# SyncE's load order in the attention stage: keys of pair n+1, values of pair n, queries of pair n+1

## The chip, the core and the metric

The kernel runs on one core of a Trainium2 chip. The core has five engines with instruction queues of their own: TensorE (PE, matmuls into PSUM; PEld is its weight load), VectorE (DVE), ScalarE (ACT), GpSimd (POOL) and SyncE (SP), which here only issues DMA transfers. An engine works through its queue in order; what it waits for on other engines or on a transfer is a semaphore. The metric is the device time of one execution in microseconds (us); lower is better.

## What is computed

Three stages follow each other: a gated delta-rule attention, and two mixing and MLP layers. The change lies in the first, whose state runs over time:

```
k_n = k / (norm(k, axis=-1) + 1e-06)
for t in range(S):
    y[:, :, t] = einsum('bhd,bhde->bhe', q[:, :, t], state)
    v_old = einsum('bhde,bhd->bhe', state, k_n[:, :, t])
    state = state + beta_t * einsum('bhd,bhe->bhde', k_n[:, :, t], v[:, :, t] - v_old)
...
u = x + mixed(x); x = u + relu(u @ w_ch1) @ w_ch2        (two layers, different mixing)
```

with batch 4, 8 heads, sequence 768, head dimension 48, and MLPs from 384 to 1536 and back.

## The kernel before

The sequence is cut into 6 chunks of 128 steps. With 4 batch entries that makes 24 units of all 8 heads; two batch entries are worked on together as g = 0 and 1, so there are NPAIR = 12 pairs of units. Pairs 0 and 1 are the first chunk, where the state is still zero.

For each pair the kernel normalises the keys, forms the Gram matrix of keys with keys and queries, inverts a triangular system in six levels (z_part and merge, x_part), solves for the values twice (the second time for the residual), writes the output and updates the state. Each engine has a function body(s), called for s = -2 to 10, in which steps of several pairs are written out by hand next to each other: in body(s) the outputs and updates of pair s-1, the higher levels of pair s, the first levels of pair s+1, and the norms and the key transposes of pair s+2.

The steps that the prediction names:

- GpSimd: `low` (L657) writes r_lo, the low part of the values to be solved for, once per g for the first and once for the second solve; `squares` (L610) writes k_sq from the raw keys; `gated_keys` (L646) writes kb, after the update matmuls of the pair before; `normalise` (L621) writes kn from the raw keys and the inverse norms. In body(s) the second `low` of pair s-1 for g = 1 stands directly ahead of squares(s+2), then follow gated_keys(s+1) and normalise(s+2).
- VectorE: `merge` (L855) after each level; `square_sums` (L955) adds up k_sq; `one_over_norms` (L962, L964); `first` (L928), a masked copy of n_h into x1; `new_state` (L896) adds the update to the state; `gram` (L913) writes nr; `right` (L865) and `residual` (L872) work on the values. In body(s) square_sums(s+2) stands between merge(s, 5, 0) and first(s+1, 0), and new_state and the two merges of level 6 follow.
- ScalarE: `root` (L1213) takes the square root of the sums, between the two output copies (L1171) of pair s-1; `keys` (L1187) evacuates the transposed keys into kq_t.
- TensorE: `z_part` (L1432), `x_part` (L1452), `output` (L1508, L1512), `update` (L1538), `old_values` (L1469), `keys` (L1555, the transposes of kn), `gram` (L1572).
- SyncE: `load_keys(pair)` waits for s_kn, that is for kn of the pair before, since the raw keys have one buffer; `load_queries(pair)` waits from pair 3 on for the output matmuls of pair - 3 (three buffers kq_t); `load_values(pair)` waits from pair 2 on for the second r_lo of pair - 2 (two buffers v_in). Each issues two transfers, one per g.

SyncE's queue is in the order of its program, and a wait in it holds all transfers behind it. The loads of pairs 0 and 1, of constants and of the rest of the start come first; then the loop over pairs that the change rewrites; then the weights of the later stages.

Of the kernel before, what the change touches and what calls it, by code (L numbers as in the profile page):

```python
# [22 lines left out]
NPAIR = NC * B // 2  # L23
# [70 lines left out]
def mirror_u(sp, mem):  # L94
    u, u_mem, half = mem["U"], mem["u_mem"], S // 2
    sp.dma_start(u_mem[0:1], u[half:half + 1]).then_inc(mem["s_spill"], 16)
    sp.dma_start(by_columns(u_mem[1:half], 2), by_columns(u[S - 1:half:-1], 2)).then_inc(mem["s_spill"], 16)
# [99 lines left out]
def network(nc, ctx, x_sb, q_t, q_mid, k, v, beta, cst, mem, weights, side):  # L197
# [185 lines left out]
    def hop_count(c, n):  # L383

        return 6 * c - min(c, 2) - max(0, c - NPAIR + 2) + n - (c < 2)
# [117 lines left out]
    with nc.Block() as block:  # L503

        @block.sync
        def _(sp):
            def load_keys(pair):
                if pair > 0:
                    sp.wait_ge(s_kn, pair)
                for g in range(2):  # L510
                    sp.dma_start(k_raw[:, g],
                                 k[2 * (pair % 2) + g, :, C * (pair // 2):C * (pair // 2) + C, :].rearrange("h p d -> p h d")
                                 ).then_inc(s_k, 16)

            def load_queries(pair):
                for g in range(2):
                    if pair >= NQ:
                        sp.wait_ge(s_c[g], hop_count(pair - NQ, 5))
                    sp.dma_start(kq_t[pair % NQ][:, g, :, 1], q_t[2 * (pair % 2) + g, pair // 2]).then_inc(s_q[pair % NQ], 16)

            def load_values(pair):
                for g in range(2):
                    if pair >= 2:
                        sp.wait_ge(s_rlo[g], 2 * pair - 2)
                    sp.dma_start(v_in[pair % 2][:, g],
                                 v[2 * (pair % 2) + g, :, C * (pair // 2):C * (pair // 2) + C, :].rearrange("h p d -> p h d")
                                 ).then_inc(s_v[pair % 2], 16)
# [11 lines left out]
            load_values(1)  # L539
            sp.dma_start(q_row[:].rearrange("p b a -> p (b a)"), q_mid).then_inc(s_q_row, 16)  # L540
            mirror_u(sp, mem)
            for pair in range(2, NPAIR):
                load_keys(pair)
                load_queries(pair)
                load_values(pair)

            def load(what):

# [1216 lines left out]
```

## Time and profile before

| | us |
|---|---|
| three timed runs: median | 1069.28 |
| lowest and highest of these runs | 1068.41, 1070.33 |
| profiled execution, its own time | 1069.15 |
| span of its trace, first to last instruction | 1067.4 |
| TensorE busy | 1017.5 (95%) |
| VectorE busy | 542.9 (51%) |
| ScalarE busy | 398.7 (37%) |
| GpSimd busy | 167.0 (16%) |
| mean granted TensorE clock, share of full speed | 0.997 |

The span is shorter than the execution's own time by what lies around it, 1.75 us. TensorE's busy time includes pipelined matmuls whose ends are modelled, so 95% does not mean that it is at its peak. GpSimd's work lies almost wholly in the first 340 us, which is the attention stage. A line such as L610 is the line of the kernel that issued an instruction.

### The profile page before, as it was taken

The page shows a single profiled execution, that of the slowest core. Times are in us where ns is not written, and L with a number is a line of the kernel's source. Part 1 is how long each engine was busy: PE and PEld are TensorE (multiplying, and loading weights), DVE is VectorE, ACT ScalarE, POOL GpSimd, SP SyncE. Part 2 cuts the span into 40 slices and gives each one's busy share as a digit, 9 for nine tenths or more (in the row PEclk, how much of TensorE's full clock was granted, in tenths as well). Part 3 has the DMA queues.
Part 4 walks back from the last instruction along what each step waited for, and adds up shares of the span by engine and source line. Part 5 has one row for each costly group of instructions (what it writes and reads, how often), then busy time and mean ns, then how long its engine had stood idle before and what let it go on. Part 6 is the DMA issues. An engine that isn't in the chain of part 4 may idle for free.

```text
span 1067.4 us, 25901 instructions
## 1 busy us (share of the span) xinstructions
PE 1017.5 (95%) x11250; PEld 958.4 (90%) x11250; DVE 542.9 (51%) x1075; ACT 398.7 (37%) x762; POOL 167.0 (16%) x216
## 2 busy tenths in 40 slices
PE   4888999999999999999999999999999999999998
PEld 3677888878888899999999999999999999999998
DVE  7778787777876642422222243564344343434222
ACT  4766777766777531321111121242112112211111
POOL 7434444444442200000000000000000000000000
PEclk9999999999999999999999999999999999999999
DMA  5122222221211140200000000120100010010001
GB/s 134 35 52 52 52 53 53 48 47 42 52 39 36 61 123 12 75 1 1 1 1 1 2 1 1 60 90 1 37 8 23 10 36 23 1 38 8 23 24 44
DMA packets 80879, 37.26 MB, mean 35 GB/s; under 512 B 53320, under 2 KB 79744, under 8 KB 80768
## 3 DMA queue, kind: packets, MB, share of 16 engines
q1 hardware_dynamic: 80768, 35.61, 12.5%
q8 instruction: 90, 1.47, 0.6%
q14 instruction: 21, 0.17, 0.1%
HBM read 30.89 MB, written 7.13 MB: 36 GB/s over the span
## 4 chain that ended last, share of the span: by engine, by line
PE 81%; issue 6%; ACT 5%; DVE 5%; POOL 2%; DMA 0%; DVEq 0%; SPq 0%; POOLq 0%; ACTq 0%
PE zb L1315 9%; PE zb L1317 9%; PE zb L1316 9%; PE xb L1315 6%; PE xb L1316 6%; PE xb L1317 6%; PE xb L1452 4%; PE pb L1315 4%; PE pb L1317 4%; PE pb L1316 4%; PE pb L1572 2%; PE cb L1496 2%; PE zb L1432 2%; ACT xi L1146 2%; PE cb L1315 1%
## 5 line engine op out<-in xcount | busy, mean ns | idle before, releaser
L760 DVE SCALAR_TENSOR_TENSOR hid_l<-zb,hid_h 128x384 fp32r<-128x384 f32 x192 | 107.0, 557 | 368.3 <-ACT hid_h L1106 368.1
L1106 ACT ACTIVATE hid_h<-zb 128x384 fp32r<-128x384 f32 x192 | 94.4, 492 | 495.7 <-PE zb L1317 495.7
L1315 PE MATMUL zb<-act_h,w1h 128*128 128x384 f32 x576 | 193.0, 335 | 0.0
L1317 PE MATMUL zb<-act_h,w1l 128*128 128x384 f32 x576 | 192.7, 334 | 0.0
L1316 PE MATMUL zb<-act_l,w1h 128*128 128x384 f32 x576 | 192.4, 334 | 0.0
L1315 PE MATMUL xb<-w2h,hid_h 128*128 128x384 f32 x384 | 133.6, 348 | 0.4
L1316 PE MATMUL xb<-w2l,hid_h 128*128 128x384 f32 x384 | 128.7, 335 | 0.0
L1317 PE MATMUL xb<-w2h,hid_l 128*128 128x384 f32 x384 | 128.6, 335 | 0.0
L855 DVE CAST_PREDICATED zi<-merge_mask,zb 128x512 f16<-128x512 uint8 x144 | 99.4, 700 | 28.2 <-PE zb L1432 27.3
L1315 PEld LDWEIGHTS zb<-act_h,w1h 128*128 128x128 f32 x576 | 108.1, 188 | 0.5
L1316 PEld LDWEIGHTS zb<-act_l,w1h 128*128 128x128 f32 x576 | 108.2, 188 | 0.0
L1317 PEld LDWEIGHTS zb<-act_h,w1l 128*128 128x128 f32 x576 | 108.1, 188 | 0.0
L1146 ACT CAST xi<-xb 128x512 f16<-128x512 f32 x144 | 85.2, 592 | 46.4 <-PE xb L1452 43.4
L913 DVE SCALAR_TENSOR_TENSOR nr<-pb,beta_now,gram_mask 128x256 f32<-128x256 f32 x180 | 74.7, 478 | 28.0 <-PE pb L1572 25.5
L733 POOL CAST a_h<-low_rank 97x127 fp32r<-97x127 f32 (+1 forms) x8 | 2.3, 292 | 536.0 <-DVE low_rank L803 536.0
L1146 ACT CAST xi_t<-xb 128x512 f16<-128x512 f32 x120 | 71.4, 595 | 16.7 <-PE xb L1452 16.7
L1315 PEld LDWEIGHTS xb<-w2h,hid_h 128*128 128x128 f32 x384 | 72.2, 188 | 2.3 <-issue 1.6
L1316 PEld LDWEIGHTS xb<-w2l,hid_h 128*128 128x128 f32 x384 | 72.3, 188 | 0.4
L1317 PEld LDWEIGHTS xb<-w2h,hid_l 128*128 128x128 f32 x384 | 72.1, 188 | 0.0
L1317 PE MATMUL pb<-w2h,hid_l 128*128 128x384 f32 x192 | 64.2, 334 | 0.0
L1315 PE MATMUL pb<-w2h,hid_h 128*128 128x384 f32 x192 | 64.2, 334 | 0.0
L1316 PE MATMUL pb<-w2l,hid_h 128*128 128x384 f32 x192 | 64.1, 334 | 0.0
(202 smaller groups left out, 1765.9 us busy)
## 6 DMA issues: line engine op xcount, KB each, us to landing
stage<-moe_w_ch SPq DMA_DIRECT2D x24, 384.0 KB, 3.3
kq_t<-q_t SPq DMA_DIRECT2D x24, 256.0 KB, 3.2
k_raw<-k SPq DMA_DIRECT2D x24, 192.0 KB, 3.6
v_in<-v SPq DMA_DIRECT2D x24, 192.0 KB, 3.1
y_mem<-x_sb SPq DMA_DIRECT2D x12, 192.0 KB, 7.0
out<-x_sb SPq DMA_DIRECT2D x12, 192.0 KB
out<-y_mem SPq DMA_DIRECT2D x8, 192.0 KB
stage<-c_dft_s SPq DMA_DIRECT2D x3, 385.0 KB, 3.2
```

The lines of the kernel that those rows point to most:

```text
L760: nc.vector.scalar_tensor_tensor(hid_l[:, f % 2], up_b[f % 2][:, 0:HALF], 0.0, hid_h[:, f % 2], ALU.max, ALU.subtract).then_inc(m_hl, 1)
L855: nc.vector.copy_predicated(blocks_all(zi[:, lv - 1, g], 1 << lv, 1), merge_mask[:, lv - 1].rearrange("p (n b) -> p n b", b=1 << lv), zb[g ...
L913: last = nc.vector.scalar_tensor_tensor(nr[c % NQ][:, g, h], gram_bank(c, g, j, n)[:, 256 * u:256 * u + 256], beta_now[:, c % 2, g, h:h + ...
L1106: nc.scalar.activation(hid_h[:, f % 2], up_b[f % 2][:, 0:HALF], ACT.Relu).then_inc(m_hh, 1)
L1146: nc.scalar.copy(blocks_all(dst, 1 << lv, 1 - n), xb[n][:].rearrange("p (n b) -> p n b", b=1 << lv)).then_inc(s_xev[n], 1)
L1315: nc.tensor.matmul(bank, ah, bh, start=start, stop=False)
L1316: nc.tensor.matmul(bank, ah, bl, start=False, stop=False)
L1317: return nc.tensor.matmul(bank, al, bh, start=False, stop=stop)
L1432: last = nc.tensor.matmul(zb[g][:, 64 * u:64 * u + 64], n_t[:, 2 * (c % 2) + g, u], blocks(x[:, u], 1 << lv, 1), start=True, stop=True)
L1452: last = nc.tensor.matmul(xb[n][:, 64 * u:64 * u + 64], a, b, start=True, stop=True)
L1496: last = nc.tensor.matmul(cb[g][lo:lo + DP, DP * h:DP * h + D], nr[c % NQ][:, g, h, lo:lo + DP], x0[:, g, h], start=True, stop=True)
L1572: last = nc.tensor.matmul(gram_bank(c, g, j, n)[:, 256 * u:256 * u + 256], pair[:, 0], pair.rearrange("p a t -> p (a t)"), start=True, sto ...
```

## The change

Two things change in SyncE's program, no others: pair 2 loads its keys and queries in a place of their own, and in the loop from pair 3 on the values of the pair before stand between keys and queries. The values of the last pair come at the end. Conditions, sizes and destinations of all transfers stay as they are, and the queues of the other four engines hold the same instructions in the same order.

```diff
-            for pair in range(2, NPAIR):
+            load_keys(2)
+            load_queries(2)
+            for pair in range(3, NPAIR):
                 load_keys(pair)
+                load_values(pair - 1)
                 load_queries(pair)
-                load_values(pair)
+            load_values(NPAIR - 1)
```

SyncE's queue before, from the values of pair 2 to the values of pair 3 (k_raw are the raw keys, kq_t the queries, v_in the values; s_kn, s_rlo and s_c are counted up by kn, by r_lo and by the matmuls into cb):

```order
L525 DMA v_in0<-v 128x8x48 [waits s_rlo0]
L525 DMA v_in0<-v 128x8x48 [waits s_rlo1]
L511 DMA k_raw<-k 128x8x48 [waits s_kn]
L511 DMA k_raw<-k 128x8x48
L519 DMA kq_t0<-q_t 128x4x128 [waits s_c0]
L519 DMA kq_t0<-q_t 128x4x128 [waits s_c1]
L525 DMA v_in1<-v 128x8x48 [waits s_rlo0]
L525 DMA v_in1<-v 128x8x48 [waits s_rlo1]
```

The same stretch now, from the keys of pair 3 to the values of pair 3:

```order
L511 DMA k_raw<-k 128x8x48 [waits s_kn]
L511 DMA k_raw<-k 128x8x48
L525 DMA v_in0<-v 128x8x48 [waits s_rlo0]
L525 DMA v_in0<-v 128x8x48 [waits s_rlo1]
L519 DMA kq_t0<-q_t 128x4x128 [waits s_c0]
L519 DMA kq_t0<-q_t 128x4x128 [waits s_c1]
L511 DMA k_raw<-k 128x8x48 [waits s_kn]
L511 DMA k_raw<-k 128x8x48
L525 DMA v_in1<-v 128x8x48 [waits s_rlo0]
L525 DMA v_in1<-v 128x8x48 [waits s_rlo1]
```

The keys of pair 3 stood behind the values of pair 2 and stand ahead of them now; the keys of pair 4, too, are now ahead of the values of pair 3. Queries keep their place behind the values of the pair before. This repeats up to pair 11.

## Rows read from the trace of the kernel before

**Rows 1.** List of waits, 0 to 300 us: waiting, releaser, us total, times, longest.

```profile
POOL k_sq L610 <- DMA k_raw<-k: 53.0, 11, 5.7
...
DVE norms L955 <- POOL k_sq L610: 16.0, 10, 3.8
...
PE zb L1432 <- DVE zi L855: 2.1, 7, 0.7
...
PE cb L1538 <- ACT x_sb L1171: 0.9, 2, 0.5
```

**Rows 2.** Timeline of SyncE's queue, turn 7: start us, us, queue, line, transfer, count.

```profile
170.16 4.99 SPq L525 DMA_DIRECT2D v_in<-v  x2
175.19 1.31 SPq L511 DMA_DIRECT2D k_raw<-k  x2
179.26 4.63 SPq L519 DMA_DIRECT2D kq_t<-q_t  x2
```

**Rows 3.** Timeline of GpSimd, turn 7; in brackets the idle time before and its releaser.

```profile
173.84 0.91 POOL L657 TENSOR_TENSOR r_lo<-v_in,r_hi 128x384 bf16<-128x384 f32 x1 [3.71 <-ACT r_hi L1161]
180.23 1.47 POOL L610 TENSOR_TENSOR k_sq<-k_raw 128x768 f32<-128x768 f32 x1 [5.48 <-DMA k_raw<-k]
...
186.34 1.48 POOL L621 TENSOR_TENSOR kn<-k_raw,norms 128x768 f32<-128x768 f32 x1 [0.17 <-POOL kb L646]
```

**Rows 4.** Timeline of VectorE, turn 7.

```profile
173.56 1.66 DVE L913 SCALAR_TENSOR_TENSOR nr<-pb,beta_now,gram_mask 128x256 f32<-128x256 f32 x4 [0.21 <-PE pb L1572]
...
177.18 1.66 DVE L913 SCALAR_TENSOR_TENSOR nr<-pb,beta_now,gram_mask 128x256 f32<-128x256 f32 x4
179.83 0.69 DVE L855 CAST_PREDICATED zi<-merge_mask,zb 128x512 f16<-128x512 uint8 x1 [0.99 <-PE zb L1432]
181.73 0.95 DVE L955 TENSOR_REDUCE norms<-k_sq 128x16 f32<-128x768 f32 x1 [1.21 <-POOL k_sq L610]
...
184.77 1.44 DVE L896 TENSOR_TENSOR state<-state,cb 48x192 f32<-48x192 f32 x4
...
187.93 0.68 DVE L855 CAST_PREDICATED zi<-merge_mask,zb 128x512 f16<-128x512 uint8 x1
```

**Rows 5.** Timeline of TensorE, turn 7.

```profile
183.57 0.92 PE L1538 MATMUL cb<-x,kb 128*48 128x48 f32 x32
...
186.74 0.40 PE L1432 MATMUL zb<-xi,n_t 128*128 128x64 f16 x8
...
188.14 0.41 PE L1432 MATMUL zb<-x,n_t 128*128 128x64 f16 x8
188.76 0.40 PE L1432 MATMUL zb<-x,n_t 128*128 128x64 f16 x8 [0.21 <-DVE zi L855]
189.00 1.07 PE L1555 MATMUL pb<-ident,kn 128*128 128x128 f32 x8
```

**Rows 6.** Timeline of all engines, turn 4, 97 to 103 us.

```profile
97.48 0.95 DVE L955 TENSOR_REDUCE norms<-k_sq 128x16 f32<-128x768 f32 x1 [1.68 <-POOL k_sq L610]
...
98.35 0.73 DVE L928 COPY_PREDICATED x<-first_mask,n_h 128x512 f16<-128x512 uint8 x1
98.47 0.22 ACT L1213 ACTIVATE norms<-norms 128x16 f32<-128x16 f32 x1 [0.70 <-DVE norms L955]
...
99.81 1.47 POOL L646 TENSOR_TENSOR kb<-kn,beta_now 128x768 f32<-128x768 f32 x1 [2.37 <-PE cb L1538]
99.93 1.94 DVE L928 COPY_PREDICATED x<-first_mask,n_h 128x512 f16<-128x512 uint8 x1
...
102.53 0.71 PE L1469 MATMUL cb<-state,kq_t 128*64 128x96 f32 x11 [1.61 <-DVE state L896]
```

**Rows 7.** Timeline of all engines, turn 3, 70 to 79 us.

```profile
70.61 1.96 DVE L928 COPY_PREDICATED x<-first_mask,n_h 128x512 f16<-128x512 uint8 x1
...
74.69 0.41 PE L1452 MATMUL xb<-zi,xi_t 128*128 128x64 f16 x8 [2.13 <-DVE zi L855]
```

**Rows 8.** Table by stretches: span, length, busy PE, PEld, DVE, ACT, POOL, clock, DMA.

```profile
76.20:78.60 2.40, 2.40 (x27) 2.34 (x25) 1.51 (x3) 0.82 (x3) 0.00 (x0) 0.50 0.03 7
```

## The prediction

> **What bounds the kernel now.** I call "turn p" the stretch of the attention stage in which GpSimd squares the raw keys of pair p; in the code it is body(p-2). Turns 3 to 11 are the ones with a load order that changes. I first read the list of waits for the attention stage, then one turn engine by engine.
>
> The list [rows 1] shows GpSimd waiting 53.0 us, 11 times, for the keys (k_sq), and VectorE in turn 16.0 us for the squares. Neither is the end: TensorE's own waits for VectorE are short, so VectorE's 16 us are mostly spent in front of an engine that would not have been ready either. This has to be sized by TensorE's gaps, not by GpSimd's.
>
> Turn 7 shows why the wait exists. SyncE sends the values of pair 6 from 170.16 to 175.15, and the keys of pair 7 only behind them, from 175.19 [rows 2]. The values wait for GpSimd's r_lo, the second of which ends at 173.84 + 0.91 = 174.75; GpSimd's next piece of work is k_sq, which starts at 180.23, 5.48 us later, when the keys are there [rows 3]. The keys' own condition is older: kn of the pair before, which lies in the turn before; in turn 7 itself kn (the condition for the keys of pair 8) ends at 186.34 + 1.48 = 187.82 [rows 3]. So the keys could have been fetched nearly 15 us earlier; they stand behind values that are not needed before the next turn.
>
> VectorE ends its merge at 179.83 + 0.69 = 180.52 and starts the sum of the squares at 181.73, after 1.21 us idle [rows 4]. From there it is dense to the merge at 187.93, which ends at 188.61; TensorE starts its next z_part at 188.76, 0.62 us after the one before it (188.14), while such groups of 8 follow each other at 0.24 us where nothing waits (188.76 to the key transposes at 189.00) [rows 4, 5]. That is 0.38 us of TensorE per turn that hangs on the squares. The rest of TensorE's queue in this turn is work.
>
> **The change part by part.** Nothing is added or removed: the same transfers with the same conditions, in another order on SyncE; the instruction order of the other four engines is untouched.
>
> *Keys first.* After kn at 187.82 the keys of pair 8 go out at once. In turn 7 it took 5.0 us from issue (175.19) to the start of k_sq (180.23) [rows 2, 3]; so they are there at about 193, and GpSimd asks for them after the next r_lo, about 27 us after 174.75, near 202. Spare: 9 us. k_sq then starts right behind r_lo, 5.5 us earlier, and its end (174.75 + 1.47 = 176.2) lies ahead of 180.52. VectorE's 1.21 us wait is gone.
>
> *What is queued behind the keys' wait.* Values of pair n and queries of pair n+1 now stand behind a wait for kn. Their own conditions come later: the values' r_lo is 10 us and more after kn, and the queries went out from 179.26, as soon as the output matmuls were done [rows 2], with nothing but the values in front. They are issued when they were before, the queries with two transfers less ahead. Cost nothing; this cover goes only if kn came 10 us later.
>
> *What is late next in an ordinary turn.* VectorE does not keep its 1.21 us: the state update (184.77) needs the update matmuls (183.57, 0.92 long for two halves, so the first half is there near 184.1) [rows 4, 5]. It moves up 0.6 us, and the merge of 187.93 to about 187.3, for which the z_part of 186.74 is done in time (187.14) [rows 5]. 0.6 is more than the 0.38 that TensorE waits, so the z_part follows at 188.38 and everything behind it moves 0.38 us. kn (187.82) is then still ahead of the key transposes (188.62). TensorE's other gaps stay, as they wait on ScalarE's round trips. The list has this z_part wait 7 times, 2.1 us in all, the longest (0.7) in turn 3 [rows 1]; the other six are turns 4, 5, 7, 8, 10, 11 at about 0.2 us visible, 0.38 start to start. Turns 6 and 9 are not among them, so they stand between 0 and 0.38; since the same work is queued there I take 0.38. Turn 4 is counted apart below, so the ordinary turns give 7 x 0.38 = **2.7 us** (bounds 5 x 0.38 = 1.9, and 3.5, if the update's 0.6 us is felt at one more merge in some turns).
>
> *Turn 4.* Here the late squares do more. VectorE waits 1.68 us for them, then its second masked copy of n_h (L928) starts at 99.93, 0.12 us behind GpSimd's kb (99.81, 1.47 us), and takes 1.94 us, ending 0.59 us after kb; the first such copy, at 98.35 with GpSimd idle, took 0.73 us [rows 6]. The Trainium skill ("SBUF — State Buffer", section "SBUF: two separate sides") has a rule for that: a VectorE operation with two SBUF inputs and a GpSimd operation share a port pair that goes to the one that starts first, for its whole length. The trace agrees with it, 1.94 against 0.73; a result of its own that rule gives for k_sq stands among the rivals. Behind the long copy comes the state update, and TensorE waits 1.61 us for it (L1469 at 102.53) [rows 6]. With k_sq early the copy starts some 1.7 us sooner, near 98.3; kb needs the update matmuls and moves up only by what these gain, 0.4 us, to 99.4: they don't meet. ScalarE's root, too, stood 0.70 us for the norms (98.47), with the output copy behind it for which TensorE's update waits [rows 6]; this wait is listed twice, once each in turns 3 and 4, 0.9 us in all and 0.5 the longest [rows 1]; I put the 0.5 in turn 3. Sum: 1.6 + 0.4 + 0.4 at the z_part = **2.4 us** (lower bound 1.0, if the copy still meets kb).
>
> *Turn 3.* The same, larger. The copy takes 1.96 us (70.61), TensorE waits 2.13 us for the merge behind it (74.69) [rows 7], 0.7 at the z_part and 0.5 at the update [rows 1]. Behind that idle stretch the granted clock is 0.50, the lower of its two levels, from 76.2 to 78.6, 2.40 us in which TensorE was busy throughout [rows 8]; at full clock that work takes 1.2 us. In turn 4 an idle 1.61 us had no such sequel, and nothing that is left in turn 3 is longer than that; so I count the clock as kept. Sum 2.1 + 0.7 + 0.5 + 1.2 = **4.5 us** (3.3 without the clock, 1.2 if the copy still meets kb).
>
> After turn 11 the MLP stages follow on TensorE, which is dense there, and their weight loads are released by the attention stage's own ends; so I expect the whole gain to stay.
>
> **Sum:** 4.5 + 2.4 + 2.7 = 9.6 us. The profiled execution took 1069.15 us (span 1067.4), 0.13 below the median of 1069.28, so either base will do: 1069.15 - 9.6 = **1059.5 us**.
>
> **The rivals.** *Only the ordinary turns gain.* In turns 3 and 4 something else is as late as the squares, for instance kb and kn, which follow the update matmuls, or the copy still meets kb. Then 1.9 to 3.5 from the ordinary turns and 1.2 + 1.0 from these two: about 5 us, 1064. For it: GpSimd's chain from the update over kb and kn to the key transposes is the next to end. Against it: in turn 7 kn is 0.8 us ahead of the moved transposes, and kb itself moves up with the update.
>
> *It is hidden anyway.* VectorE's slack eats the gain: another wait takes the z_part's place, and the time stays within 2 us, 1067 to 1071. For it: TensorE's busy share is so high that the visible waits are tenths. Against it: the waits of turns 3 and 4 are microseconds and name VectorE.
>
> *Slower: the squares now hold VectorE.* k_sq leaves a place where VectorE stood idle for 174.75 to 176.22, where VectorE works (173.56 to 178.84 without a break) [rows 4]. If each k_sq held it for its 1.47 us, as kb held the masked copy, and TensorE felt all of it, nine turns would cost 13.2, net of 9.6 gained: 3.6 slower, 1073. It decides from 0.99 us of hold on, which is the idle time ahead of the merge at 179.83; with that leeway kept the cost is only 9 x 0.48 = 4.3 and 5 us of gain remain. Against it: four nr operations (173.56) took 1.66 us beside GpSimd's r_lo (173.84), and four took 1.66 us at 177.18 with GpSimd idle [rows 3, 4]; these, with one input from PSUM, were not held.
> By the page named above, only operations with two SBUF inputs or in a two-port mode would be held; the rows just given agree with it, and no run here shows the other kind beside k_sq.
>
> **How the numbers follow.** Forecast, 8 to 12.5 us gained: 0.72. Only part of it, 3 to 8 us: 0.14. More than 12.5: 0.04. Hidden: 0.06. Slower: 0.04. What a measurement of this kernel can tell from no change is 0.2%, 2.1 us. So faster 0.90, same 0.06, slower 0.04. The range leaves out the two last cases, what is above 12.5 and the smaller half of the partial gain: 1056.5 to 1063.5.
>
> **What would show it.** In the trace of the changed kernel k_sq follows r_lo without a wait in nine turns, and the sum of squares (L955) follows its merge. Right: both long copies fall to about 0.7 us, the 2.13 and 1.61 us waits and the clock of 0.50 are gone, and the z_part's wait for VectorE is off the list. Wrong: L955 still waits; a copy of 1.9 us remains; SyncE shows values or queries waiting for kn; or nr and merges at the new place of k_sq take longer than before.

## The result and the profile after

| | before | changed |
|---|---|---|
| median of 4 runs | 1069.05 us (1068.41 to 1070.33) | 1060.16 us (1059.35 to 1061.11) |
| ratio, 95% interval | | 0.9916 (0.9899 to 0.9933) |
| profiled execution, its span | 1069.15, 1067.4 us | 1059.85, 1058.1 us |

The changed kernel is faster by 8.9 us by the medians and by 9.3 us between the two profiled executions. The times of all kernels here are those of undisturbed runs; two disturbed ones, 1411.68 us of the kernel before and 5504.45 us of the kernel with the memsets, are left out. The kernel before was timed again beside the experiments, with medians of 1068.57 us (11 runs) and 1068.91 us (18 runs), so half a microsecond between sessions has no meaning. In the changed kernel's profile the line numbers behind the loop over pairs are 3 higher (k_sq is L613, the sum of squares L958, the masked copy L931, the state update L899, the merge L858, kb L649, kn L624, z_part L1435, the key transposes L1558).

The list of waits, 0 to 300 us, answers [rows 1]; columns as there.

```profile
POOL kb L649 <- PE cb L1541: 65.1, 8, 8.5
DVE norms L958 <- POOL k_sq L613: 3.6, 1, 3.6
POOL k_sq L613 <- DMA k_raw<-k: 3.5, 2, 2.2
PE zb L1435 <- DVE zi L858: 1.1, 2, 0.6
```

GpSimd's wait for keys fell from 53.0 us in 11 cases to 3.5 in 2, VectorE's for squares from 16.0 in 10 cases to 3.6 in 1, TensorE's z_part wait from 2.1 in 7 to 1.1 in 2. The two z_part waits that are left are turn 2's (0.40, as long in before) and turn 3's (0.65). TensorE's waits for the state (1.6), the merge (2.1) and ScalarE's copy (0.9) are off the list. What GpSimd saves it does not keep: it now waits 65.1 us for TensorE's update matmuls ahead of kb. That is where an engine off the path should spend its time.

SyncE's own list of waits, over the whole run, shows the same exchange; first before, then after.

```profile
SPq L525 <- POOL r_lo L657: 206.1, 20, 28.9
SPq L511 <- POOL kn L621: 9.6, 2, 7.7
```

```profile
SPq L525 <- POOL r_lo L660: 137.2, 20, 13.6
SPq L519 <- PE cb L1515: 65.9, 18, 4.1
SPq L511 <- POOL kn L624: 60.5, 11, 19.7
```

The queue's waits on these loads add up to much the same (before 206.1 + 9.6 and 52.1 for the queries, after 137.2 + 65.9 + 60.5); what changed is which load bears them. In before, the values' wait (206.1) stood ahead of the keys. Now the keys wait for their own condition (60.5 in 11 cases).

Turn 7 in the changed kernel, first SyncE's timeline (it answers [rows 2]), then GpSimd's [rows 3], VectorE's [rows 4] and TensorE's [rows 5]:

```profile
153.52 1.00 SPq L511 DMA_DIRECT2D k_raw<-k  x2
163.20 4.98 SPq L525 DMA_DIRECT2D v_in<-v  x2
172.30 4.63 SPq L519 DMA_DIRECT2D kq_t<-q_t  x2
180.83 1.00 SPq L511 DMA_DIRECT2D k_raw<-k  x2
```

```profile
166.88 0.91 POOL L660 TENSOR_TENSOR r_lo<-v_in,r_hi 128x384 bf16<-128x384 f32 x1 [3.70 <-ACT r_hi L1164]
167.75 1.47 POOL L613 TENSOR_TENSOR k_sq<-k_raw 128x768 f32<-128x768 f32 x1
177.69 1.48 POOL L649 TENSOR_TENSOR kb<-kn,beta_now 128x768 f32<-128x768 f32 x1 [8.47 <-PE cb L1541]
```

```profile
166.60 1.66 DVE L916 SCALAR_TENSOR_TENSOR nr<-pb,beta_now,gram_mask 128x256 f32<-128x256 f32 x4 [0.21 <-PE pb L1575]
172.87 0.69 DVE L858 CAST_PREDICATED zi<-merge_mask,zb 128x512 f16<-128x512 uint8 x1 [0.99 <-PE zb L1435]
173.47 0.95 DVE L958 TENSOR_REDUCE norms<-k_sq 128x16 f32<-128x768 f32 x1
177.23 1.47 DVE L899 TENSOR_TENSOR state<-state,cb 48x192 f32<-48x192 f32 x4 [0.49 <-PE cb L1541]
```

```profile
181.15 0.65 PE L1435 MATMUL zb<-x,n_t 128*128 128x64 f16 x16
181.64 1.06 PE L1558 MATMUL pb<-ident,kn 128*128 128x128 f32 x8
```

The keys of pair 7 now go out at 153.52, 9.68 us ahead of the values of pair 6 (163.20). k_sq follows r_lo without idle time, and the four nr beside it take 1.66 us, as in [rows 4]. The sum of squares follows its merge with no idle time, where it stood 1.21 us. VectorE then waits 0.49 us for the update matmuls. The two z_parts in front of the key transposes stand in one row of 16: the gap between them is gone.

Turn 3's masked copies and the second of turn 4 (VectorE's timeline), to be held against the 1.94 us of [rows 6] and the 1.96 us of [rows 7], and the table by stretches for 72 to 80 us, which holds the stretch of the lowered clock of [rows 8] (columns as there):

```profile
67.62 0.73 DVE L931 COPY_PREDICATED x<-first_mask,n_h 128x512 f16<-128x512 uint8 x1
69.33 0.69 DVE L931 COPY_PREDICATED x<-first_mask,n_h 128x512 f16<-128x512 uint8 x1
...
94.77 0.69 DVE L931 COPY_PREDICATED x<-first_mask,n_h 128x512 f16<-128x512 uint8 x1
```

```profile
72.00:80.00 8.00, 6.91 (x160) 6.04 (x160) 5.03 (x11) 6.87 (x14) 7.47 (x10) 1.00 0.26 52
```

Both long copies are gone, and with them the idle stretch and the clock of 0.50 behind it; the same stretch of before has a mean of 0.79.

**Where the 9.3 us lie.** The start of the key transposes marks the same place in every turn. From one such start to the next:

| from turn to turn | before, start to start | after, start to start | gained |
|---|---|---|---|
| 2 to 3 | 47.67 to 76.40 | 48.23 to 73.69 | 3.27 |
| 3 to 4 | 76.40 to 106.02 | 73.69 to 99.70 | 3.61 |
| 4 to 11 | 106.02 to 303.79 | 99.70 to 294.48 | 2.99 |
| sum | | | 9.87 |

The seven ordinary turns gained 0.28 to 0.64 us each. The clock of 0.50 came just behind turn 3's transposes (76.2 to 78.6), so about 1.1 us of the second row belong to turn 3 (from the transposes to the first x_part behind them, TensorE took 2.39 us in before, 76.40 to 78.79, and 1.31 in after, 73.69 to 75.00). Turn 2 starts 0.56 us later in the profiled run of after. Its load order is unchanged, and over all ten kernels that were profiled this start lies between 47.67 and 49.31 us with no relation to the load order. The granted clock from 22 to 28 us was 0.72 in before and 0.52 in after (first before, then after):

```profile
22.00:28.00 6.00, 4.20 (x42) 3.61 (x44) 4.29 (x9) 3.80 (x7) 4.40 (x7) 0.72 0.37 66
```

```profile
22.00:28.00 6.00, 4.84 (x42) 4.24 (x44) 4.16 (x8) 3.85 (x7) 4.26 (x7) 0.52 0.38 69
```

9.87 - 0.56 = 9.31, the whole difference of the spans: nothing was given back behind turn 11. By the chain that ended last (part 4 of the page; before, then after), TensorE's share rose at the cost of VectorE's, GpSimd's and of issue:

```profile
PE 81%; issue 6%; ACT 5%; DVE 5%; POOL 2%; DMA 0%; DVEq 0%; SPq 0%; POOLq 0%; ACTq 0%
```

```profile
PE 91%; ACT 5%; DVE 2%; issue 1%; DMA 0%; POOL 0%; DVEq 0%; SPq 0%; ACTq 0%
```

### The profile page after: what moved, and what is told of

It reads as the page before. It is cut to its first block, busy times and chain, and to the rows that moved or that the text cites. A ratio compares the mean times of both kernels' runs of the same rounds, so it can differ in the third digit from the quotient of the medians.

```text
span 1058.1 us, 25901 instructions
## 1 busy us (share of the span) xinstructions
PE 1014.0 (96%) x11250; PEld 956.6 (90%) x11250; DVE 541.3 (51%) x1075; ACT 398.0 (38%) x762; POOL 165.8 (16%) x216
## 3 DMA queue, kind: packets, MB, share of 16 engines
q8 instruction: 90, 1.47, 0.6%
## 4 chain that ended last, share of the span: by engine, by line
PE 91%; ACT 5%; DVE 2%; issue 1%; DMA 0%; POOL 0%; DVEq 0%; SPq 0%; ACTq 0%
PE zb L1318 9%; PE zb L1320 9%; PE zb L1319 9%; PE xb L1318 6%; PE xb L1319 6%; PE xb L1320 6%; PE xb L1455 6%; PE pb L1575 4%; PE pb L1318 4%; PE pb L1320 4%; PE pb L1319 4%; PE zb L1435 3%; PE cb L1499 2%; ACT xi L1149 2%; PE cb L1515 2%; PE cb L1511 2%
## 5 line engine op out<-in xcount | busy, mean ns | idle before, releaser
L858 DVE CAST_PREDICATED zi<-merge_mask,zb 128x512 f16<-128x512 uint8 x144 | 99.5, 700 | 28.4 <-PE zb L1435 27.6
```

Of the source, the lines that this page charges most:

```text
L858: nc.vector.copy_predicated(blocks_all(zi[:, lv - 1, g], 1 << lv, 1), merge_mask[:, lv - 1].rearrange("p (n b) -> p n b", b=1 << lv), zb[g ...
```

## The experiments

The theory: the keys stood behind the values' wait in SyncE's order; nothing else matters, and the gain is the sum of turn 3 (4.5), turn 4 (2.4) and the ordinary turns (2.7). The rivals: that the ordinary turns carry most, that the new place of k_sq costs something at VectorE, or that another part of the new order (where the queries and values stand) does the work.

**One part of the change undone at a time.** Three kernels keep the new order everywhere but in one place.

*Turn 3 alone old:*

```diff
-            for pair in range(3, NPAIR):
+            load_values(2)
+            load_keys(3)
+            load_queries(3)
+            for pair in range(4, NPAIR):
```

> Only the keys of pair 3 stand behind the values of pair 2 again; all later pairs keep the new order. Theory (the gain is uneven: turn 3 is worth 4.5 us with its clock, turn 4 2.4, each ordinary turn 0.38): 1060.2 + 4.5 = about 1064.7; in the trace turn 3 shows VectorE's second masked copy near 1.9 us behind kb, TensorE waits about 2 us for the merge, and the granted clock falls to 0.5 behind that; no other turn shows a wait for k_sq. Rival (an even gain: 8.9 us over nine turns, 1.0 each): 1061.2.

Measured: 1064.42 us (1063.92 to 1064.71), ratio to before 0.9958 (0.9945 to 0.9971): 4.3 us above the changed kernel. VectorE's timeline in turns 3 and 4, one line of TensorE's list of waits, and the clock from 76 to 79 us:

```profile
71.68 1.95 DVE L934 COPY_PREDICATED x<-first_mask,n_h 128x512 f16<-128x512 uint8 x1
...
99.30 0.69 DVE L934 COPY_PREDICATED x<-first_mask,n_h 128x512 f16<-128x512 uint8 x1
```

```profile
PE xb L1458 <- DVE zi L861: 2.1, 1, 2.1
```

```profile
76.00:79.00 3.00, 2.74 (x31) 2.61 (x29) 2.77 (x5) 1.49 (x3) 0.49 (x1) 0.50 0.66 131
```

The late load alone brings back the whole set: the long copy, 2.1 us of idle TensorE, and behind it the lower clock. Turn 3's term is shown, its clock with it: 4.3 us by the medians, and 4.23 in the trace (3.14 from turn 2's transposes to turn 3's, 1.09 behind them), for a forecast of 4.5.

*Turn 4 alone old:*

```diff
-            for pair in range(3, NPAIR):
+            load_keys(3)
+            load_values(2)
+            load_queries(3)
+            load_values(3)
+            load_keys(4)
+            load_queries(4)
+            for pair in range(5, NPAIR):
```

> Only the keys of pair 4 stand behind the values of pair 3 again. Theory (turn 4 is worth 2.4 us): about 1062.6, with the long masked copy and TensorE's wait of about 1.6 us for the state in turn 4 alone, and no fall of the clock behind it. Rival (even gain): 1061.2.

Measured: 1061.70 us (1059.73 to 1063.3), ratio 0.993 (0.9903 to 0.9957): 1.5 us above the changed kernel, but this median says little. The four runs lie on both sides of it, two at 1059.73 and 1060.80, as short as the changed kernel's, and two at 1062.61 and 1063.30, at what was expected. The trace is of the run of 1060.80; in it turn 4 lost 0.72 us (26.73 us from transposes to transposes, 26.01 in the changed kernel). All engines, turn 4, 93 to 98 us:

```profile
93.29 0.95 DVE L964 TENSOR_REDUCE norms<-k_sq 128x16 f32<-128x768 f32 x1 [0.89 <-POOL k_sq L619]
95.75 0.68 DVE L937 COPY_PREDICATED x<-first_mask,n_h 128x512 f16<-128x512 uint8 x1
95.86 1.87 POOL L655 TENSOR_TENSOR kb<-kn,beta_now 128x768 f32<-128x768 f32 x1 [2.61 <-PE cb L1547]
```

VectorE waits for the squares again, but 0.89 us instead of 1.68 [rows 6]. So the copy starts 0.11 us ahead of kb, where in before it started 0.12 us behind it. This time the copy keeps its 0.68 us, and kb takes 1.87 instead of 1.47. Turn 4's large term thus hangs on which of the two is first, by a tenth of a microsecond. That the two longer runs are those in which kb came first would fit, but no trace of them was kept. That in before it was turn 3's lateness that put them in the bad order is argued, not shown. Why the wait came out 0.8 us shorter with the same transfers in front is open; the trace shows only that the two key transfers went out in 1.20 us instead of 2.41.

*Turns 5 to 11 old:*

```diff
-            for pair in range(3, NPAIR):
+            for pair in range(3, 5):
...
-            load_values(NPAIR - 1)
+            load_values(4)
+            for pair in range(5, NPAIR):
+                load_keys(pair)
+                load_queries(pair)
+                load_values(pair)
```

> Turns 3 and 4 have the new order, turns 5 to 11 the old one. Theory (0.38 us in each of seven ordinary turns): loses 2.7 to 3.0, so about 1063; VectorE waits 1.1 to 1.5 us for the squares in seven turns again, TensorE only 0.2 visible in most. Rival (even gain, seven ninths of it): 1067.

Measured: 1062.61 us (1062.07 to 1063.03), ratio 0.9939 (0.9916 to 0.9962): 2.45 us above the changed kernel, for a term of 2.7. Two lines of the list of waits, 0 to 300 us:

```profile
POOL k_sq L617 <- DMA k_raw<-k: 41.2, 9, 5.5
PE zb L1439 <- DVE zi L862: 1.2, 3, 0.6
```

GpSimd waits 41.2 us for keys again. In the trace turns 5 to 11 lost 1.93 us against the changed kernel (0.16 to 0.47 each); another 0.58 lies in turn 4, which has the new order here, so it is no part of the term. The 0.2 us that were expected at the z_part in most turns show only in turn 5 (the other two waits of the list are turns 2 and 3); in turn 7 there is no listed wait, but from the z_parts to the transposes it takes 0.79 us, where the changed kernel takes 0.49. The rival that the ordinary turns carry most falls.

**Is it the order of the keys, or something else in the new order?** Two kernels free the keys in other ways.

*Values last* (keys, queries, values):

```diff
-                load_values(pair - 1)
                 load_queries(pair)
+                load_values(pair - 1)
```

> New order, but queries of pair n+1 ahead of the values of pair n: keys, queries, values. Theory (only the keys' place ahead of the values matters; values and queries are both early enough anyway): 1060.2 within 1 us. Rival (the values' own place is part of the gain, or values now come late behind the wait for the output matmuls): over 2 us slower than the changed kernel, with VectorE's first correction of the values (right) waiting for a transfer.

Measured: 1060.26 us (1059.62 to 1061.38), ratio 0.992 (0.9892 to 0.9948), the changed kernel's time within 0.1 us. Where queries and values stand among themselves makes no difference that these runs can tell.

*The old order with a third buffer for the values*, so that the values of pair n wait for r_lo of pair n-3 and hold nobody up (k_sq moves into a part of x_sb that is still unused then, to make room; the other lines that choose a values' buffer by pair % 2 take pair % 3):

```diff
-    v_in = last_of(2, "v_in", [C, 2, H, D], F32)
+    v_in = last_of(3, "v_in", [C, 2, H, D], F32)
...
-                    if pair >= 2:
-                        sp.wait_ge(s_rlo[g], 2 * pair - 2)
-                    sp.dma_start(v_in[pair % 2][:, g],
+                    if pair >= 3:
+                        sp.wait_ge(s_rlo[g], 2 * pair - 4)
+                    sp.dma_start(v_in[pair % 3][:, g],
```

> The old order (keys, queries, values), but a third buffer for the values, so that the values of pair n wait for r_lo of pair n-3, one turn earlier (k_sq gives its room and lies in a part of x_sb that is still unused). Theory (the loss was the values' wait at the head of the queue, not the order of transfers as such): the keys go out early again and the time is that of the changed kernel, 1060.2 within 1.5 us; GpSimd's waits for keys fall from 53 us to a few. Rival (it is the order or the company of the transfers): it stays near 1069, with k_sq still waiting.

Measured: 1060.11 us (1059.56 to 1060.36), ratio 0.9913 (0.9896 to 0.993). One line of the list of waits, and SyncE's timeline:

```profile
POOL x_sb L611 <- DMA k_raw<-k: 3.5, 2, 2.3
```

```profile
150.16 1.25 SPq L526 DMA_DIRECT2D v_in<-v  x2
154.02 0.99 SPq L512 DMA_DIRECT2D k_raw<-k  x2
```

The values go out ahead of the keys, as in before, but without a wait of their own; GpSimd's wait for keys (k_sq is written to x_sb here) is as short as in the changed kernel, and the gain is the same. This is the cleanest evidence that it was the wait at the head of the queue and not the order as such; k_sq's new place adds nothing on top of the new order (the kernel with the memsets below has both, at 1059.99 us), and in the old order it was not run alone. The third buffer costs SBUF, where the reordering costs nothing.

**Does k_sq at its new place hold VectorE?** Two kernels put more GpSimd work behind each k_sq from turn 3 on, one that reads SBUF and one that only writes it (both use the k_sq place of the kernel above; their work goes into a spare tile).

```diff
+                if c > 2:
+                    for n in range(5):
...
+                        nc.gpsimd.tensor_tensor(spare[:], k_raw[:], k_raw[:], ALU.mult).then_inc(s_more, 1)
```

> The changed kernel with five more GpSimd multiplications of the size of k_sq behind each k_sq from turn 3 on, from the raw keys into a spare tile, so that GpSimd is busy while VectorE does its nr, merges and both masked copies. Theory (only the masked copies, with two inputs in SBUF, are held by a GpSimd operation that reads SBUF): the copies rise from 0.7 to 1 to 2 us, nr and merges stay at 1.66 for four and 0.69, and the time rises by 3 to 18 us, to 1063 to 1078. Rival (k_sq beside VectorE's other work costs VectorE, too): nr or merges get longer as well. Second rival (nothing is held): 1060.

Measured: 1067.69 us (1066.91 to 1069.34), ratio 0.999 (0.998 to 1.0001): 7.5 us above the changed kernel. GpSimd's and VectorE's timelines in turn 7:

```profile
173.39 8.01 POOL L621 TENSOR_TENSOR spare<-k_raw 128x768 f32<-128x768 f32 x5
181.91 1.72 POOL L657 TENSOR_TENSOR kb<-kn,beta_now 128x768 f32<-128x768 f32 x1 [0.51 <-PE cb L1549]
```

```profile
174.44 1.66 DVE L924 SCALAR_TENSOR_TENSOR nr<-pb,beta_now,gram_mask 128x256 f32<-128x256 f32 x4
...
178.56 1.55 DVE L939 COPY_PREDICATED x<-first_mask,n_h 128x512 f16<-128x512 uint8 x1
...
180.60 0.83 DVE L973 TENSOR_SCALAR norms<-norms 128x16 f32<-128x16 f32 x1
```

In this turn kb still waits for TensorE (0.51), so GpSimd is not late itself. The nr, with an input in PSUM, keep their 1.66 us for four. The masked copy takes 1.55 instead of 0.7 and the small operation on norms 0.83 instead of 0.17: 1.5 us of hold. The ordinary turn from 158.54 to 186.44 is 27.90 us long, against 27.31 in the changed kernel (154.33 to 181.64): 0.59 lost of 1.5 held, and the other turns from 5 on lost 0.57 to 0.59. Turns 3 and 4 lost more, 1.76 and 1.64 us. There the second copy took 1.90, in turn 3 TensorE stood 1.6 us for the merge behind it, and kb started right behind the multiplications with no wait for TensorE; there GpSimd may itself be late, and this run does not divide the two. The second kernel:

```diff
+                if c > 2:
+                    for n in range(9):
...
+                        nc.gpsimd.memset(spare[:], 0.0).then_inc(s_more, 1)
```

> The same with nine memsets of the spare tile, which take about the same stretch of GpSimd but read nothing. Theory (it is the reading that collides): copies at 0.7, time as the changed kernel, 1060.2 within 1.5. Rival (any busy GpSimd holds the copies, or delays kb): copies above 1 us and 1063 or more.

Measured: 1059.99 us (1059.87 to 1060.86, three runs), ratio 0.9915 (0.9894 to 0.9936): no difference from the changed kernel. The same two timelines, turn 7:

```profile
170.20 7.11 POOL L621 MEMSET spare<- 128x768 f32 x9
```

```profile
175.38 0.73 DVE L939 COPY_PREDICATED x<-first_mask,n_h 128x512 f16<-128x512 uint8 x1
...
176.72 0.63 DVE L973 TENSOR_SCALAR norms<-norms 128x16 f32<-128x16 f32 x1
```

7.11 us of memsets leave the copy at 0.73 and the time where it was. So a busy GpSimd does not hold the copy by itself; the multiplications, which read SBUF, do (the two kernels also differ in the kind of instruction). And one k_sq in its new place, beside nr and merges, holds nothing: the long operations show up only where the extra work reaches the copies and the norms.

**Could the long copy have been avoided in the old order?** In the old kernel, the masked copy of the second half is put ahead of the reciprocal of the norms, so that it starts before kb:

```diff
-                one_over_norms(s + 2)
                 first(s + 1, 1)
+                one_over_norms(s + 2)
```

> The kernel before, with the old load order, and one swap on VectorE: the second masked copy (first) ahead of the two small operations on the norms. The copy then starts 0.4 us sooner, ahead of kb in turns 3 and 4. Theory (the hold behind kb is a part of what the late keys cost in these turns): both copies fall to 0.7, TensorE's waits of 2.1 and 1.6 us get 1.0 to 1.3 shorter each, and the clock may stay up: 2 to 4 us faster than before, 1065 to 1067. Rival (the copies are long for another reason, or kb is then held and costs the same): 1069 within 1 us.

Measured: 1072.21 us (1069.13 to 1074.02), ratio 1.0028 (1.0015 to 1.0041): slower than before, where both theories expected 1070 at most. VectorE's and GpSimd's timelines in turn 3:

```profile
71.89 0.73 DVE L928 COPY_PREDICATED x<-first_mask,n_h 128x512 f16<-128x512 uint8 x1
72.53 1.43 DVE L962 TENSOR_SCALAR norms<-norms 128x16 f32<-128x16 f32 x1
```

```profile
72.15 1.77 POOL L646 TENSOR_TENSOR kb<-kn,beta_now 128x768 f32<-128x768 f32 x1 [2.37 <-PE cb L1538]
74.33 1.48 POOL L621 TENSOR_TENSOR kn<-k_raw,norms 128x768 f32<-128x768 f32 x1 [0.40 <-DVE norms L964]
```

The copy is short, as meant. But the hold has moved on to the next operation that kb can hold: the scaling of the norms, 16 numbers per partition, took 1.43 us instead of 0.17, and ended with kb. TensorE waits 2.12 us for the merge behind it, as long as in before. The same 1.43 to 1.44 us stand in turn 4 and in turn 5. In turn 5 the kernel before had no held operation at all, and it lasted 29.44 us from transposes to transposes here, 27.65 there. Also kn now waits 0.40 us for the norms. So avoiding one meeting with kb made a third turn meet it. Of the profiled run's 2.5 us over before, 1.6 lie ahead of turn 2, at a clock of 0.50 from 24 to 30 us, and 0.9 in turns 3 to 11: turn 5 lost 1.79, turns 3 and 4 together gained 0.70. How much of the 3 us in the medians comes from the start is left open.

## Why the prediction was right

**The sum.** 9.6 us were forecast, 9.3 came between the profiles and 8.9 by the medians.

| term | forecast | between the profiles | undone alone, medians | undone alone, its turns in the trace |
|---|---|---|---|---|
| turn 3 with its clock | 4.5 | 4.4 (3.27 + about 1.1) | 4.3 | 4.23 |
| turn 4 | 2.4 | 2.5 (3.61 - about 1.1) | 1.5 | 0.72 |
| turns 5 to 11 | 2.7 | 2.99 | 2.45 | 1.93 |

Undone alone, the three come to less than the 8.9 of the whole, above all because of turn 4.

**Keys early enough.** The keys of pair 7 went out 14.2 us ahead of their k_sq (153.52 to 167.75), where 5.0 had been enough in before: 9 us to spare, as forecast. They go out right after kn, too; in turn 7 kn ended at 179.33 + 1.48 = 180.81 and the keys of pair 8 went out at 180.83:

```profile
179.33 1.48 POOL L624 TENSOR_TENSOR kn<-k_raw,norms 128x768 f32<-128x768 f32 x1 [0.17 <-POOL kb L649]
```

**Nothing queued behind them suffers.** Values and queries were issued when their own conditions came: in turn 7 the queries went out 9.34 us ahead of the next key transposes (172.30 to 181.64; before 9.74, from 179.26 to 189.00 [rows 2, 5]), and the values of pair 6 18.44 us ahead (before 18.84). Swapping the two (values last) moved nothing.

**What is late next.** As forecast, VectorE runs into the update matmuls (0.49 us at the state update), and in the ordinary turns the z_part's wait is gone all the same.

**Sized by TensorE's gaps, not by the waits that shrank.** GpSimd's wait fell by 49.5 us and VectorE's by 12.4; the time fell by 9. This was the choice that made the sum come out.

**What was off.** Four places.
- Turn 3's z_part wait (0.7) was counted as gone. It stayed, at 0.65:

```profile
73.45 0.40 PE L1435 MATMUL zb<-x,n_t 128*128 128x64 f16 x8 [0.65 <-DVE zi L858]
```

  In that turn VectorE is busy without a break from 66.15 to this merge (72.64 + 0.67 = 73.31); its own work is the limit there, and the squares were long done (61.69 + 1.47). The list of waits names the last releaser, not what made it late. So one of the four terms of turn 3's 4.5 was worth nothing, and that the turn still came to 4.4 is partly luck. Measured from start to start on TensorE, the stop at the merge was worth 2.29 us (z_part to x_part 2.53 in before, 72.16 to 74.69, and 0.24 in after), for 2.1 forecast, and the one at the update 0.75 (1.61, 68.67 to 70.28, against 0.86), for 0.5: the visible waits understated these two stops by 0.44 us together, which made up for most of the z_part's 0.7.
- The reading of the list's seven z_part waits was wrong by one: the seven of 0 to 300 us are turns 2, 3, 4, 5, 7, 8 and 10. Turn 2's 0.40 is no part of the change, and turn 11's wait (0.21, at 303.55) lies behind the window. The sum did not use turn 2's, so it was not hurt. The prediction's sign that this wait would be off the list was not met, since turn 2's and turn 3's stayed.
- The ordinary turns gave 0.43 us on average instead of 0.38: turns 8 and 10 gave 0.57 and 0.64. The bound of 3.5 had allowed for that.
- Turn 4's 1.6 us was taken as a fixed price of late squares. It is the price of losing a race by 0.12 us; with turn 3 mended and the race won, the same late load cost 0.72 us. As a part of the whole change the term was right, as a price of its own it was not.

**The rivals.** *Only the ordinary turns gain* falls by the first table: turns 3 and 4 gave 6.88 of 9.87. *Hidden anyway* falls by the result. *Slower, since k_sq holds VectorE*: the operations beside k_sq kept their lengths (1.66 us for four nr). The reads experiment shows what a hold costs: where GpSimd's reads were stretched until they met a copy, 1.5 us of hold cost 0.59 us a turn, so 0.9 us were absorbed. The prediction's leeway of 0.99 is close to that by chance. It is VectorE's idle time ahead of a merge, and it stands untouched in the reads kernel, since the hold came behind it; what went there is VectorE's wait for the update matmuls (0.49 in the changed kernel, none here). VectorE's timeline of the reads kernel, turn 7:

```profile
177.09 0.69 DVE L866 CAST_PREDICATED zi<-merge_mask,zb 128x512 f16<-128x512 uint8 x1 [0.99 <-PE zb L1443]
...
182.22 1.44 DVE L907 TENSOR_TENSOR state<-state,cb 48x192 f32<-48x192 f32 x4
```

So what a hold ahead of that merge would cost was not tried. The Trainium skill ("SBUF — State Buffer", section "SBUF: two separate sides") says that a VectorE operation with two SBUF inputs contends only with a GpSimd operation that reads SBUF, and one in a two-port mode with any. The rows agree on both: the copy was held by multiplications (1.55 to 1.90) and not by memsets (0.73), while the scaling of the norms was held by multiplications (0.83) and, until the end of a memset, by memsets too (0.63, against 0.17). That the scaling runs in a two-port mode is inferred from this; no row names the mode. The prediction gave the rule without its condition that GpSimd reads SBUF; kb does, so its own use of it stands.

## What to carry to other kernels

A load queue that is served in order is only as early as the wait at its head: list for each load when its own condition is met and when its data is wanted, and put the loads whose condition comes first in front; no buffer is needed for that. Size such a change turn by turn at the engine that sets the end, since here 53 us of waiting were worth 9, and nearly half of that lay in one turn where a late load had further effects. Where two engines held each other up, moving one operation only picked the next victim here; making the late input early took away the meeting itself.

## What the runs showed of the hardware

- An operation on 128 x 16 numbers took 1.43 us instead of 0.17 where GpSimd had started kb, 0.38 us before it. Its small size did not protect it from being held.
- A start 0.11 us ahead or 0.12 us behind decided which of two engines was held: the copy took 0.68 or 1.94 us, kb 1.87 or 1.47.
- TensorE's granted clock fell to 0.50 behind 2.1 us of idle time in turn 3 of before, of the kernel with turn 3 old, and of the one with the copy first (0.50 from 79 to 81 us there). Behind 1.6 us, in the kernel with the multiplications, it stayed at 1.00, from 74 to 76 us too:

```profile
72.00:74.00 2.00, 0.45 (x15) 0.45 (x16) 1.92 (x5) 0.85 (x3) 1.83 (x2) 1.00 0.02 4
...
76.00:78.00 2.00, 2.00 (x42) 1.60 (x39) 0.60 (x1) 2.00 (x6) 1.07 (x2) 1.00 0.85 172
```

  The lowered clock cost about 1.1 us behind turn 3's transposes on top of the idle time, and is part of why turn 3 weighed more than turn 4.
